# Dealing one head's value products 1, 4 and 4 over three slots, with an earlier identity load and short buffers laid last

## What was changed

Three things. In `SLOT_V` the nine key blocks of the first head's first product (head 0 of the pair, first 256 queries) were dealt three, three and three to slots four, five and six; they become one, four and four, in every head pair. The load of the identity matrix is issued on ScalarE's queue ahead of the activation table load instead of behind ScalarE's two copies of keys. Five short SBUF buffers are allocated behind the large ones and the identity instead of in their midst, which moves `inv_wide`, `o_t`, `xt`, `w_hi`, `w_lo`, `ident` and `ones` 400 bytes per partition forward.

```diff
-SLOT_V = {4: [(0, 0, 0, 3)], 5: [(0, 0, 3, 6)], 6: [(0, 0, 6, KB)], 7: [(0, 1, 0, 5)], 8: [(0, 1, 5, KB)],
+SLOT_V = {4: [(0, 0, 0, 1)], 5: [(0, 0, 1, 5)], 6: [(0, 0, 5, KB)], 7: [(0, 1, 0, 5)], 8: [(0, 1, 5, KB)],
...
-        neg_max = sb("neg_max", [P, NK])
-        row_sum = sb("row_sum", [P, 2, NK])
-        row_inv = sb("row_inv", [P, QUAD])
-        row_cols = sb("row_cols", [P, QUAD])
-        row_tmp = sb("row_tmp", [P, NK])
...
         ident = sb("ident", [P, P])
         ones = sb("ones", [P, P])
+        row_inv = sb("row_inv", [P, QUAD])
+        row_cols = sb("row_cols", [P, QUAD])
+        neg_max = sb("neg_max", [P, NK])
+        row_sum = sb("row_sum", [P, 2, NK])
+        row_tmp = sb("row_tmp", [P, NK])
...
+            act.dma_start(ident[:, :], eye).then_inc(const_in.sem, 16)
             a.preload_act_table_set("natural_log_exp_and_others")
...
                 a.copy(kt[low, 0, cols], k_raw[low, 0, cols]).then_inc(first_hi.sem, 1)
-            act.dma_start(ident[:, :], eye).then_inc(const_in.sem, 16)
```

## What the kernel has to compute

```python
q_pool = q.reshape(B, H, S // 2, 2, D).mean(axis=3)
scores = np.matmul(q_pool, k.transpose(0, 1, 3, 2)) / np.sqrt(D)
scores = scores - np.max(scores, axis=-1, keepdims=True)
attn = np.exp(scores)
attn = attn / (np.sum(attn, axis=-1, keepdims=True) + 1e-09)
x = np.matmul(attn, v)            # -> (B * 576, 512)
h = x @ moe_w_in                  # 512 -> 2048
x = softplus(h) @ moe_w_out       # 2048 -> 512
xn = x / np.sqrt(np.mean(x * x, axis=-1, keepdims=True) + 1e-06) * rms_g
g = xn @ w_gate                   # 512 -> 1536
out = (silu(g) * (xn @ w_val)) @ w_out
```

## The kernel as it stood

| | before |
|---|---|
| median of 3 runs | 681.44 us (680.71 to 682.34) |
| the profiled execution | 680.52 us, span 678.6 us, granted clock 1.00 |
| TensorE busy, 0 to 17.4 us | 12.56 of 17.40 us |
| TensorE busy, 72 to 99 us | 26.99 of 27.00 us |
| VectorE, ScalarE, GpSimd busy, 72 to 99 us | 23.80, 22.22, 22.20 us |
| chain that ended last | 95% TensorE, 2% ScalarE, 2% DMA, 1% VectorE |

### Profiler output for the unedited kernel

The page is one execution under the profiler, slowest core; times in us unless marked ns, Lnnn a source line. Parts: engine busy times, 40 slices in busy tenths (PEclk is TensorE's granted clock), DMA queues, the critical chain, the costliest instruction groups (busy, mean ns, idle before and its releaser), DMA issues.

```text
span 678.6 us, 11212 instructions
## 1 busy us (share of the span) xinstructions
PE 670.3 (99%) x4192; PEld 660.4 (97%) x4192; DVE 433.6 (64%) x591; ACT 416.7 (61%) x747; POOL 460.3 (68%) x454
## 2 busy tenths in 40 slices
PE   7999999999999999999999999999999999999998
PEld 6999999999999999999999999999999999999998
DVE  5889898988989856512798056215993364137961
ACT  4888797887879876644554466345554565354541
POOL 5887977878797547675764766666666666666653
PEclk9999999999999999999999999999999999999999
DMA  7734627173461233443443454544444644434432
GB/s 160 175 83 111 143 51 192 25 170 86 108 151 43 81 96 109 129 129 115 140 125 110 140 172 129 134 125 123 126 125 121 175 124 136 128 101 147 125 100 88
DMA packets 42150, 82.34 MB, mean 121 GB/s; under 512 B 6448, under 2 KB 9072, under 8 KB 42096
## 3 DMA queue, kind: packets, MB, share of 16 engines
q1 hardware_dynamic: 39568, 78.90, 43.8%
q10 hardware_dynamic: 2528, 2.72, 1.2%
HBM read 79.20 MB, written 2.40 MB: 120 GB/s over the span
## 4 chain that ended last, share of the span: by engine, by line
PE 95%; ACT 2%; DMA 2%; DVE 1%; SPq 0%; issue 0%; PEldq 0%
PE ps L787 21%; PE ps L789 21%; PE ps L788 21%; PE ps L750 11%; PE ps L737 10%; PE ps L727 6%; PE ps L728 6%; DMA ident<-in_eye 1%; ACT big_hi L418 1%; ACT prob L422 1%; DVE big_lo L581 1%; DMA k_raw<-in_kT 0%; DVE prob L700 0%; PE ps L859 0%; ACT w_hi L412 0%; DVE prob L574 0%
## 5 line engine op out<-in xcount | busy, mean ns | idle before, releaser
L388 POOL TENSOR_TENSOR w_lo<-k_raw,w_hi 128x512 fp32r<-128x512 f32 x204 | 267.7, 1320 | 160.5 <-ACT w_hi L412 160.4
L412 ACT CAST w_hi<-k_raw 128x512 fp32r<-128x512 f32 x204 | 125.2, 619 | 135.1 <-PE ps L789 120.7
L787 PE MATMUL ps<-xt_hi,w_hi 128*128 128x384 f32 x480 | 161.4, 336 | 0.0
L788 PE MATMUL ps<-xt_lo,w_hi 128*128 128x384 f32 x480 | 160.4, 334 | 0.0
L789 PE MATMUL ps<-xt_hi,w_lo 128*128 128x384 f32 x480 | 160.4, 334 | 0.0
L574 DVE TENSOR_SCALAR_CACHE_REDUCE prob<-ps 128x1152 f32<-128x1152 f32 x72 | 97.6, 1356 | 24.8 <-PE ps L728 22.0
L787 PE MATMUL ps<-big_hi,w_hi 128*128 128x384 f32 x336 | 113.3, 337 | 0.0
L789 PE MATMUL ps<-big_hi,w_lo 128*128 128x384 f32 x336 | 113.0, 336 | 0.0
L788 PE MATMUL ps<-big_lo,w_hi 128*128 128x384 f32 x336 | 112.9, 336 | 0.0
L418 ACT CAST big_hi<-ps 128x512 fp32r<-128x512 f32 (+1 forms) x144 | 89.0, 641 | 37.9 <-PE ps L737 36.9
L581 DVE TENSOR_TENSOR big_lo<-ps,big_hi 128x512 fp32r<-128x512 f32 (+1 forms) x144 | 102.2, 750 | 2.8 <-ACT big_hi L418 1.7
(11 more groups left out here) (65 smaller groups left out, 933.7 us busy)
## 6 DMA issues: line engine op xcount, KB each, us to landing
k_raw<-in_w_stream SPq DMA_DIRECT2D x204, 256.0 KB, 2.7
k_raw<-in_kT SPq DMA_DIRECT2D x30, 288.0 KB, 4.5
q_raw<-in_qT SPq DMA_DIRECT2D x30, 288.0 KB, 5.5
v_raw<-in_v SPq DMA_DIRECT2D x16, 288.0 KB, 5.7
out_x<-prob ACTq DMA_DIRECT2D x12, 192.0 KB, 3.5
inv_wide<-inv_rows SPq DMA_DIRECT2D x8, 144.0 KB, 4.1
inv_wide<-inv_rows SPq DMA_DIRECT2D x8, 128.0 KB, 3.7
inv_rows<-row_cols SPq DMA_DIRECT2D x32, 1.1 KB
```

The costliest lines, as they stand in the source:

```text
L388: g.tensor_tensor(w_lo[:, s, :], w_raw[:, s, :], w_hi[:, s, :].bitcast(F32), ALU.subtract).then_inc(w_ready.sem, 1)
L412: a.copy(w_hi[:, s, :], w_raw[:, s, :]).then_inc(whi_ok.sem, 1)
L787: mm(dst, wh, hi_of(k), start=first and n == 0, stop=False)
L788: mm(dst, wh, lo_of(k), start=False, stop=False)
```

## Measured

Run time stayed within half a per cent, up by 0.27%.

The changed kernel took 682.81 us (median of 19 runs, 681.95 to 684.99); the kernel before, run beside it on the same chip, 681.16 us (19 runs). The ratio is 1.0027, with a 95% interval of 1.0021 to 1.0034: 1.8 us slower (1.4 to 2.3), clear of noise and a little over half of the 3.2 us forecast.

The account below looks back on a forecast made before the run. TensorE was taken to bound the attention stage, just ahead of the other engines in slots four to six. Eight pairs at 0.4 us made 3.2 us, with zero for buffers and almost nothing for the identity: 684.7 us, range 683.0 to 686.0.

Parts of the forecast that it names:

- the 0.4 us per pair for the deal: Attention slots four to six: two blocks moved out of slot four cost 0.4 us per head pair, 3.2 us over eight.
- the zero for the moved buffers: Short SBUF buffers moved behind the large ones: no row showed a price, so zero was put.
- slot five's scores begin no sooner: Slot five: scores still begin near 80.06 us after VectorE's maximum, leaving TensorE idle for the 0.48 us given up.
- some slack: Slots five and six: some slack is taken up before the added blocks cost time, leaving 0.4 us per head pair.
- 0.2 and 0.2: Slots five and six: a fourth block pushes slot six's scores about 0.2 us past the maximum; slot six's block adds 0.2.
- no later slot gives the loss back: Slots after six: each is full of TensorE work, so none gives back the 0.4 us per head pair.
- The earlier identity: Opening: transposes start about 1.2 us sooner, almost nothing kept; GpSimd's query split may be delayed some 0.2 us.
- the 1.2 us of the opening: Opening: strongest way to no loss, kept whole with slot four's idle time filled, about 680.2 us; chance of faster 0.05.

## Looking back

### Why the forecast had the side right and the size wrong

The main cause: the two value blocks taken from slot four, 0.48 us of TensorE work, left it idle there, because slot five's scores must wait until VectorE has read slot four's scores out of the same score banks, and that moment does not move. In the changed kernel TensorE stands idle for 0.33 us ahead of slot five's scores in every pair; in seven of the eight the profile names the maximum, in the first GpSimd's query split, which ended 0.04 us later. The two blocks then come again in slots five and six. With the new deal alone the kernel took 683.48 us, 1.0042 times the kernel before, and a pair took 0.33 us longer; with the deal alone undone it took 680.01 us, a ratio of 0.9993. When the maximum in slot four was cut to a third of its columns, the kernels with 1, 4 and 4 and with 3, 3 and 3 took 676.61 and 676.54 us: without that wait the deal hardly matters, though these two kernels also spare VectorE 0.80 us per pair.

The Trainium skill, page "Perfetto Trace Analysis", section "Optimizing Tensor Performance", advises to rotate independent matmul groups through different PSUM banks, so that emptying one overlaps the next group's matmuls. The trace agrees with the price of not doing so: every slot's scores (one tile of the first pair apart) go into the same three banks, and in seven of the eight pairs 0.33 us of idle time is put down to the maximum that empties them.

Two terms of the forecast's sum failed, both in size: the 0.4 us per pair for the deal, which measured 0.33, and the zero for the moved buffers, which gave back 0.07 us per pair. Point by point:

- That slot five's scores begin no sooner, whatever slot four gives up: right. They start 1.51 us after slot four's maximum begins, with three blocks and with one.
- 0.4 us per pair, 3.2 us in all: this term was too large. The deal costs 0.33 us per pair, by two comparisons (29.93 against 29.60 us, and 29.87 against 29.53 with the buffers moved in both). Of the 0.48 us of the two blocks, about 0.15 us filled time that TensorE had already been losing while it waited for maxima: by the starts of matmuls, slot six's scores came 0.05 us late and lost another 0.08 behind their first matmul, and slot seven's lost 0.03. The forecast allowed for some slack, but only 0.08 us of it. With the new deal alone slots five and six grew by 0.19 and 0.18 us and slot seven shrank by 0.03, where the forecast had 0.2 and 0.2. Over the whole attention the deal cost 2.64 to 2.79 us.
- That no later slot gives the loss back: nearly right for the slots, of which only slot seven gave back its 0.03 us, but the passage from attention to MLPs gave back 0.21 us. It took 7.09 us before and 6.88 in the changed kernel, and 6.88 with the deal alone. Before, TensorE's transposes there waited 0.26 us for VectorE's split; with the new deal no such wait is named.
- The moved short buffers were put at zero: wrong, and the second half of the miss. Alone they made the kernel 0.7 us faster (0.1 to 1.3), and a pair 0.07 us shorter, so that over the attention 0.36 to 0.38 us were gained, and 0.51 with 1, 4 and 4 blocks and the identity moved too. The score matmuls of slots four and zero start a few nanoseconds closer together, 0.02 us per slot, which is a little over half of the 0.07. Why the addresses matter was not found; no other engine's operation times show it.
- The earlier identity was to be worth almost nothing, or cost 0.2 us by delaying the second head's keys: the first half was right as far as is known (no run had it alone, but with it and the buffers moved a pair took 29.53 us, as with the buffers alone), and the second is not borne out. Over the eight profiled kernels the second head's key split on GpSimd began between 11.81 and 13.02 us, both of them with the identity in its old place, and slot four's scores always followed 5.07 to 5.18 us later. So the landing of those keys ends the opening. The 0.30 us that the opening gained in the changed kernel's profile is within that spread.
- That the 1.2 us of the opening might be kept whole and the idle time of slot four filled, giving no loss: neither happened.

The rows behind the 0.33 us, first of the kernel before, then of the changed one (start us, us, engine, line, operation):

```profile
83.14 0.28 PE L750 MATMUL ps<-big_lo,vv 128*128 128x256 f32 x1
83.31 0.41 PE L727 MATMUL ps<-kt,qt_hi 128*128 128x384 f32 x1
83.56 0.34 PE L728 MATMUL ps<-kt,qt_lo 128*128 128x384 f32 x1
...
87.40 1.36 DVE L574 TENSOR_SCALAR_CACHE_REDUCE prob<-ps 128x1152 f32<-128x1152 f32 x1
```

```profile
83.86 0.34 PE L728 MATMUL ps<-kt,qt_hi 128*128 128x384 f32 x1
84.04 0.34 PE L729 MATMUL ps<-kt,qt_lo 128*128 128x384 f32 x1
...
88.09 1.36 DVE L575 TENSOR_SCALAR_CACHE_REDUCE prob<-ps 128x1152 f32<-128x1152 f32 x1 [0.28 <-PE ps L729]
```

Before, the last value matmul of slot five starts at 83.14 us; value matmuls follow each other in 0.12, so the scores could have started at 83.26 and started at 83.31. The first two score matmuls stand 0.25 us apart before and 0.18 after. From the start of slot four's maximum (78.55 and 78.90 us) to that of slot seven's VectorE took 8.85 us before, with no wait named, and 9.19 after, waiting for TensorE twice; with the blocks dealt 5, 2 and 2 it took 8.86. So VectorE set the pace of this stretch before, and the two added blocks handed it to TensorE.

In sum, of the 3.2 us forecast, 2.64 to 2.79 were the deal's, less 0.21 at the passage and less 0.4 to 0.7 for the buffers. That leaves 1.7 to 2.2 us, and 1.8 us was measured. The side was no luck: the idle time came where it was forecast and for the reason given. The measured 682.81 us lies just below the range, which began at 683.0 us; that range was counted from 681.44 us, while beside the changed kernel the kernel before took 681.16, and this 0.28 us is part of the miss. As a difference, 1.6 to 4.6 us were forecast and 1.4 to 2.3 measured.

### What to carry to other kernels

Before moving work out of a slot of a busy engine, look for the next wait behind it: if the engine's next instruction can't start sooner, the time is idle, and the work is paid a second time where it lands. Work that is independent of the wait belongs ahead of it, as much as fits; 5, 2 and 2 cost nothing where 1, 4 and 4 cost 0.33 us per pair. Losses of a few hundredths of a microsecond at the starts of slots don't show as idle time in the records, only in the distance between starts; count them before rounding a forecast.

### What the runs showed of the hardware

Moving five buffers of 400 bytes per partition in all from the midst of the large ones to their end made the attention 0.07 us per pair quicker in all three kernels in which it could be seen apart (29.53 against 29.60 us, twice, and 29.87 against 29.93), with the same instructions in the same order there.

In the profiled execution of the kernel with 5, 2 and 2, TensorE had run nine transposes from 14.48 us on and then waited 1.66 us for GpSimd ahead of slot four's scores at 17.60 us, and while it ran them the granted clock fell. Windows of that execution (us from and to, their length, TensorE busy, granted clock, share of DMA engines, GB/s):

```profile
17.50:19.00 1.50, 1.40 (x6) 0.81 0.04 11
19.00:20.00 1.00, 1.00 (x4) 0.50 0.00 0
20.00:21.00 1.00, 1.00 (x5) 0.50 0.00 0
21.00:22.00 1.00, 1.00 (x7) 0.58 0.85 249
22.00:23.00 1.00, 1.00 (x11) 1.00 1.04 258
```

For about three microseconds it had half the clock, the 1.2 GHz level. The matmuls at 19.05 and 19.37 us stood 0.32 us apart, those at 23.57 and 23.75 0.18, and slot four took 5.97 us in that pair against 4.29 in the later ones. This execution took 682.76 us, the longest of its kernel's ten. In the kernel with the short buffers moved alone TensorE waited longer in the same place, 2.02 us, and the clock stayed at 1.00. Of the ten executions with 5, 2 and 2, one more had a mean granted clock of 0.997 and took 682.62 us; the other eight had 0.999 or 1.00 and took 680.90 to 681.64 us. So the longer times go with a lower clock, which comes in some executions of a kernel and not in others; where it fell in those that were not profiled is open. The Trainium skill, page "TensorE: Matmul & The Clock Gate", Part 1 (the clock gate), says of the clock's rise at the start of a kernel that it comes after a different number of matmuls from one run of the same kernel to the next. No run here shows that for the rise; for the fall, the mean clocks of these ten executions fit it.
